# Attention, feed-forward and eight experts on one core: the experts' input split over two rounds per chunk, its sums on VectorE, part of the first expert's work on ScalarE

### What does this kernel compute?

```python
def _attn_ref(q, k, v):                      # q, k, v: 4 x 8 x 576 x 64
    scores = scale * np.matmul(q, k.transpose(0, 1, 3, 2))
    mask = (rel >= 0) & (rel < window)       # window 64
    scores = np.where(mask, scores, -1000000000.0)
    scores = scores - np.max(scores, axis=-1, keepdims=True)
    attn = np.exp(scores)
    attn = attn / (np.sum(attn, axis=-1, keepdims=True) + 1e-09)
    return np.matmul(attn, v).astype(np.float32)

def _moe_ref(x, w_in, w_out):                # x: 2304 x 512, d_ff 2048
    h = x @ w_in
    g = np.where(h > 0.0, h, alpha * (np.exp(np.minimum(h, 0.0)) - 1.0))
    return (g @ w_out).astype(np.float32)

def _moe2_ref(x, w_gate, w1, w2):            # 8 experts, F 1024
    logits = x @ w_gate
    logits = logits - logits.max()
    P = np.exp(logits)
    for _ in range(8):
        P /= P.sum(1, keepdims=True) + 1e-09
        P /= P.sum(0, keepdims=True) + 1e-09
        P *= N / E
    out = np.zeros((N, D), dtype=np.float32)
    for e in range(E):
        h = np.maximum(x @ w1[e], 0.0)
        ye = h @ w2[e]
        out += P[:, e:e + 1] * ye
    return out.astype(np.float32)
```

### Which lines change?

- The split of a chunk is spread over two windows: pieces 0 to 2 in the window that it was in (steps 3 to 5), pieces 3 to 6 in steps 1 and 2 of the next. The four sums of chunks 1 to 3 move from GpSimd to VectorE, just ahead of piece 3; those of chunk 0 stay on GpSimd, now at the end of window 14.
- The gate product goes in two parts of 24 matmuls, inside up steps 2 and 4; the logits are read at step 3 of the window, the maximum is found in window 18 instead of 17, and the eight normalizations run in windows 19 to 22 instead of 18 to 22.
- The ReLU of rounds 16 to 23 (expert 0) moves from VectorE to ScalarE, and so do 4 of 7 output accumulations of rounds 16 to 19, those that are plain copies from PSUM.
- Semaphore counts follow: the waits on `f_done`, `y_read` and `c_read` go through helpers that pick the engine that did the work.

```diff
-    XPREP = {0: {1: (CHUNKS - 1, 0), 3: (CHUNKS - 1, 1), 5: (CHUNKS - 1, 2)},
-             1: {0: (CHUNKS - 1, 3), 2: (CHUNKS - 1, 4), 4: (CHUNKS - 1, 5), 6: (CHUNKS - 1, 6)}}
-    XSUMS = {0: CHUNKS - 1}
     GATE_WINDOW = FF_ROUNDS - 2
+    XPREP = {w: {at: [] for at in range(STEPS)} for w in range(ROUNDS + 1)}
+    for at, w, p in ((1, 0, 0), (3, 0, 1), (5, 0, 2), (0, 1, 3), (2, 1, 4), (4, 1, 5), (6, 1, 6)):
+        XPREP[w][at].append((CHUNKS - 1, p))
     for c in range(CHUNKS):
-        XPREP[GATE_WINDOW + c] = {p: (CHUNKS + c, p) for p in range(STEPS)}
-        XSUMS[GATE_WINDOW + c] = CHUNKS + c
-    MAX_WINDOW = GATE_WINDOW + CHUNKS - 1
+        w = GATE_WINDOW + c
+        for p in range(3):
+            XPREP[w][3 + p].append((CHUNKS + c, p))
+        for at, p in ((1, 3), (1, 4), (2, 5), (2, 6)):
+            XPREP[w + 1][at].append((CHUNKS + c, p))
+    MAX_WINDOW = GATE_WINDOW + CHUNKS
     SCALE_WINDOW = FF_ROUNDS + HALVES * CHUNKS
-    SINK_HOPS = [(MAX_WINDOW + 1, 4)] + [(MAX_WINDOW + 2 + i // 2, 4 * (i % 2)) for i in range(SINKHORN_STEPS - 1)]
+    SINK_HOPS = [(MAX_WINDOW + 1 + i // 2, 4 * (i % 2)) for i in range(SINKHORN_STEPS)]
     P_HOP = (SCALE_WINDOW - 1, 2)
     assert SINK_HOPS[-1] < P_HOP
...
+
+
+        PLAIN = range(FF_ROUNDS, SCALE_WINDOW)
+        COPIED = range(FF_ROUNDS, FF_ROUNDS + CHUNKS)
+        COPY_STEPS = (0, 2, 3, 6)
+
+        def wait_f(engine, r, n):
+
+            if r in PLAIN:
+                engine.wait_ge(f_relu, 4 * (r - FF_ROUNDS) + n)
+            elif r < FF_ROUNDS:
+                engine.wait_ge(f_done, 4 * r + n)
+            else:
+                engine.wait_ge(f_done, 4 * (r - len(PLAIN)) + n)
+
+        def y_count(r, step):
+
+            n = STEPS * r - len(COPY_STEPS) * len([i for i in COPIED if i < r])
+            if r in COPIED:
+                return n + len([i for i in range(step + 1) if i not in COPY_STEPS])
+            return n + step + 1
+
+        def wait_y(engine, r, step):
+
+            if r in COPIED and step in COPY_STEPS:
+                engine.wait_ge(y_copied, len(COPY_STEPS) * (r - FF_ROUNDS) + COPY_STEPS.index(step) + 1)
+            else:
+                engine.wait_ge(y_read, y_count(r, step))
 
         block = ctx.enter_context(nc.Block())
...
                 pool.wait_ge(x_lo_done, n + 1)
                 if cc >= CHUNKS:
 
-                    pool.wait_ge(c_done, STEPS * (GATE_WINDOW + c) + 2)
+                    pool.wait_ge(c_done, STEPS * (GATE_WINDOW + c) + 5)
                 nc.gpsimd.tensor_tensor(a11, a11, a21, ALU.subtract).then_inc(x_added, 1)
                 pool.wait_ge(x_added, m + 1)
                 nc.gpsimd.tensor_tensor(a21, a21, a22, ALU.add).then_inc(x_added, 1)
...
                     weight_lo(g + 1, 0, 1)
                 if w >= 1:
                     pool.wait_ge(s_lo_done, STEPS * (w - 1) + STEPS)
-                if w in XSUMS:
-                    x_sums(XSUMS[w])
+                if w == 0:
+                    x_sums(CHUNKS - 1)
                 if g > 0 and c == 0:
...
+                if w == GATE_WINDOW:
+                    x_sums(CHUNKS)
 
...
-                    act.wait_ge(x_added, 4 * cc + (3, 1, 2, 4)[p - 3])
+                    done = (3, 1, 2, 4)[p - 3]
+                    if cc <= CHUNKS:
+                        act.wait_ge(x_added, 4 * cc + done)
+                    else:
+                        act.wait_ge(x_added_dve, 4 * (cc - CHUNKS - 1) + done)
                 if n >= 2:
                     act.wait_ge(x_stored[n % 2], 16 * (n // 2))
...
+            def relu(r, i):
+                if r not in PLAIN:
+                    return
+                quarter = (H11, H22, H21, H12)[i]
+                if i < 3:
+                    act.wait_ge(c_read, 3 * r + i + 1)
+                    nc.scalar.activation(hq(r, quarter), hq(r, quarter), ACT.Relu).then_inc(f_relu, 1)
+                else:
+                    act.wait_ge(c_done, STEPS * r + STEPS)
+
+                    act.wait_ge(s_lo_done, STEPS * (r - 1))
+                    nc.scalar.activation(pair2(hq(r, quarter)), c_banks(r, 6), ACT.Relu).then_inc(f_relu, 1)
+
+            def copy_y(r, step):
+                if r not in COPIED:
+                    return
+                quarter = (H11, H11, H21, H22, H22, H21, H12)[step]
+                c = r % CHUNKS
+                act.wait_ge(d_done, STEPS * r + step + 1)
+                if step == 0:
+
+                    act.wait_ge(x_lo_done, STEPS * (CHUNKS + c + 1))
+                nc.scalar.activation(yq(c, quarter), d_banks(r, step), ACT.Copy).then_inc(y_copied, 1)
 
 
             act.wait_ge(valued, UNITS)
...
                 if down:
                     hi(before, 4)
                     hi(before, 5)
+                    copy_y(before, 0)
                 x_piece(0)
                 weights(1)
                 if down:
                     hi(before, 6)
                 if up:
                     elu_exp(r, 0)
+                    relu(r, 0)
                     hi(r, 0)
                 x_piece(1)
                 weights(2)
                 if up:
                     snap_u2(r)
+                if down:
+                    copy_y(before, 2)
                 x_piece(2)
                 weights(3)
                 if up:
                     snap_p7(r)
+                if down:
+                    copy_y(before, 3)
                 x_piece(3)
                 weights(4)
-                if w == MAX_WINDOW + 1:
-                    act.wait_ge(shift_placed, 1)
-                    nc.scalar.activation(gate[:], gate[:], ACT.Exp, bias=gate_shift[0:TT, :]).then_inc(gate_exped, 1)
                 if up:
                     elu_exp(r, 1)
+                    relu(r, 1)
                 x_piece(4)
                 weights(5)
                 if up:
                     elu_exp(r, 2)
+                    relu(r, 2)
...
+                if w == MAX_WINDOW:
+                    act.wait_ge(shift_placed, 1)
+                    nc.scalar.activation(gate[:], gate[:], ACT.Exp, bias=gate_shift[0:TT, :]).then_inc(gate_exped, 1)
                 if up:
                     elu_exp(r, 3)
+                    relu(r, 3)
                 x_piece(6)
...
                 nc.vector.tensor_tensor(pair2(hq(r, quarter)), c_banks(r, step), pair2(hq(r, quarter)), ALU.add) \
                     .then_inc(c_read, 1)
 
+            def x_sums(cc):
+                c = cc % CHUNKS
+                a11, a12, a21, a22 = (yq(c, i) for i in range(4))
+                m = 4 * (cc - CHUNKS - 1)
+
+                dve.wait_ge(c_done, STEPS * (GATE_WINDOW + c) + 5)
+                dve.wait_ge(x_lo_done, STEPS * cc + 3)
+                nc.vector.tensor_tensor(a11, a11, a21, ALU.subtract).then_inc(x_added_dve, 1)
+                dve.wait_ge(x_added_dve, m + 1)
+                nc.vector.tensor_tensor(a21, a21, a22, ALU.add).then_inc(x_added_dve, 1)
+                dve.wait_ge(x_added_dve, m + 2)
+                nc.vector.tensor_tensor(a22, a22, a11, ALU.subtract).then_inc(x_added_dve, 1)
+                dve.wait_ge(x_added_dve, m + 3)
+                nc.vector.tensor_tensor(a12, a12, a22, ALU.subtract).then_inc(x_added_dve, 1)
+
             def act_f(r, i):
 
...
                 if r < FF_ROUNDS:
                     dve.wait_ge(elu_exped, 4 * r + i + 1)
-                    done = nc.vector.scalar_tensor_tensor(h, pair2(etmp[:, i % 2, :]), -1.0, src, ALU.add, ALU.max)
-                elif r < SCALE_WINDOW:
-                    done = nc.vector.tensor_scalar(h, src, 0.0, None, ALU.max)
+                    nc.vector.scalar_tensor_tensor(h, pair2(etmp[:, i % 2, :]), -1.0, src, ALU.add, ALU.max) \
+                        .then_inc(f_done, 1)
                 else:
...
-                    dve.wait_ge(f_done, 4 * r + 4)
-                    dve.sem_inc(c_read, 1)
+                    nc.vector.scalar_tensor_tensor(h, src, 0.0, weight, ALU.max, ALU.mult).then_inc(f_done, 1)
 
             def add_y(r, step):
+                if r in COPIED and step in COPY_STEPS:
+                    return
...
-                if first and step in (0, 2, 3, 6):
-                    done = nc.vector.tensor_copy(acc, d_banks(r, step))
-                else:
-                    dve.wait_ge(y_read, STEPS * r + step)
-                    if SCALE_WINDOW <= r < SCALE_WINDOW + CHUNKS:
...
-                done.then_inc(y_read, 1)
+                if r < CHUNKS and step in COPY_STEPS:
+                    nc.vector.tensor_copy(acc, d_banks(r, step)).then_inc(y_read, 1)
...
...
                 dve.wait_ge(sink_step, at + 3)
 
             def gate_work(w, at):
-                if at == 1 and GATE_WINDOW <= w <= MAX_WINDOW:
+                if at == 3 and GATE_WINDOW <= w < MAX_WINDOW:
                     c1 = w - GATE_WINDOW
                     nc.vector.tensor_copy(gate[:, :, c1 * CHUNK_TILES:(c1 + 1) * CHUNK_TILES],
```

(97 more changed lines are left out.)

33 lines of the change are left out of this document (18 added, 15 removed).

### What does the profiler show before the change?

The page is one execution under the profiler, slowest core; times in us unless marked ns, Lnnn a source line. Parts: engine busy times, 40 slices in busy tenths (PEclk is TensorE's granted clock), DMA queues, the critical chain, the costliest instruction groups (busy, mean ns, idle before and its releaser), DMA issues.

```text
span 2097.3 us, 40576 instructions
## 1 busy us (share of the span) xinstructions
PE 1990.7 (95%) x15000; PEld 1959.6 (93%) x15000; DVE 1628.3 (78%) x2431; ACT 873.4 (42%) x1675; POOL 669.1 (32%) x536
## 2 busy tenths in 40 slices
PE   6776999999888999999999999999999999999998
PEld 5655899999878999999999999999999999999998
DVE  5774887787566888988878878878888888788785
ACT  5664565655342323333333434324333333433324
POOL 6433223322333233442332232232332332333310
PEclk9997999999888999999999999999999999999999
DMA  7786766656567467666757667666666766667553
GB/s 151 174 219 245 278 202 202 212 196 213 207 228 252 159 205 242 212 216 216 228 193 234 217 203 233 204 224 212 216 213 206 235 215 208 213 218 229 190 182 102
DMA packets 191794, 440.51 MB, mean 210 GB/s; under 512 B 85872, under 2 KB 85872, under 8 KB 191600
## 3 DMA queue, kind: packets, MB, share of 16 engines
q1 hardware_dynamic: 191600, 437.92, 64.6%
HBM read 400.05 MB, written 37.82 MB: 209 GB/s over the span
## 4 chain that ended last, share of the span: by engine, by line
PE 76%; DVE 8%; issue 6%; POOL 4%; ACT 3%; DMA 1%; SPq 1%; DVEq 0%; ACTq 0%; POOLq 0%
PE ps L1089 24%; PE ps L1091 24%; PE ps L1093 24%; DVE ss L799 1%; DVE yacc L871 1%; DVE hb L845 1%; DVE hb L827 1%; DMA x_store<-pbx 1%; PE ps L1139 1%; PE ps L1041 1%; ACT etmp L664 1%; PE ps L1077 1%; POOL scratch L440 1%; ACT etmp L669 1%; PE ps L1055 1%
## 5 line engine op out<-in xcount | busy, mean ns | idle before, releaser
L1089 PE MATMUL ps<-xs,w1t 128*128 128x288 f32 x2240 | 667.1, 298 | 30.9 <-DVEq L857 11.7
L652 ACT ACTIVATE ss<-hb 128x576 fp32r<-128x576 f32 x560 | 371.5, 681 | 755.7 <-DVE hb L853 313.0
L1089 PE MATMUL ps<-ss,w2t 128*128 128x288 f32 x2240 | 666.8, 298 | 8.2 <-DVE yacc L871 7.3
L1091 PE MATMUL ps<-ss,w2t 128*128 128x288 f32 x2240 | 670.3, 299 | 0.0
L1093 PE MATMUL ps<-ss,w2t 128*128 128x288 f32 x2240 | 667.3, 298 | 0.0
L1091 PE MATMUL ps<-xs,w1t 128*128 128x288 f32 x2240 | 666.2, 297 | 0.0
L1093 PE MATMUL ps<-xs,w1t 128*128 128x288 f32 x2240 | 665.8, 297 | 0.0
L871 DVE TENSOR_TENSOR yacc<-ps,yacc 128x576 f32<-128x576 f32 x528 | 398.0, 754 | 153.1 <-PE ps L1093 151.0
L1089 PEld LDWEIGHTS ps<-xs,w1t 128*128 128x128 f32 x2240 | 426.7, 190 | 35.3 <-issue 30.6
L1089 PEld LDWEIGHTS ps<-ss,w2t 128*128 128x128 f32 x2240 | 426.9, 191 | 11.8 <-DVE ss L799 6.7
L799 DVE TENSOR_TENSOR ss<-hb,ss 128x576 fp32r<-128x576 f32 x560 | 421.8, 756 | 19.6 <-ACT ss L652 10.6
(11 more groups left out here) (91 smaller groups left out, 1528.5 us busy)
## 6 DMA issues: line engine op xcount, KB each, us to landing
xs<-x_store SPq DMA_DIRECT2D x560, 576.0 KB, 3.7
wraw<-moe_w_dram SPq DMA_DIRECT2D x32, 1024.0 KB, 6.8
x_store<-pbx SPq DMA_DIRECT2D x56, 576.0 KB, 3.7
pbx<-p_store SPq DMA_DIRECT2D x28, 288.0 KB, 4.2
scratch<-q_dram SPq DMA_DIRECT2D x32, 144.0 KB, 4.0
scratch<-k_dram SPq DMA_DIRECT2D x32, 144.0 KB, 4.2
scratch<-v_dram SPq DMA_DIRECT2D x32, 144.0 KB, 3.2
out_dram<-wraw SPq DMA_DIRECT2D x24, 192.0 KB, 2.5
```

The source lines that it names most:

```text
L652: nc.scalar.activation(ss[:, step, 0, :], hq(r, PIECE_HOME[p]), ACT.Copy).then_inc(s_hi_done, 1)
L1089: nc.tensor.matmul(bank, w_parts[:, step, 0, cols], hi, start=step in FRESH and kt == 0, stop=False, skip_group_check=True)
L1091: nc.tensor.matmul(bank, w_parts[:, step, 0, cols], lo, start=False, stop=False, skip_group_check=True)
```

### What were the times without the change?

| | us |
|---|---|
| median of 3 runs (lowest to highest) | 2100.0 (2097.92 to 2100.67) |
| time of the profiled execution | 2099.05 |
| its span in the trace | 2097.3 |
| TensorE matmul (PE) busy | 1990.7 (95%) |
| VectorE (DVE) busy | 1628.3 (78%) |
| ScalarE (ACT) busy | 873.4 (42%) |
| GpSimd (POOL) busy | 669.1 (32%) |

### What did the forecast say?

The prediction took TensorE to bound the kernel, at 22.4 us per undisturbed window. Gains of 30 us in windows 14 to 17, 14 in windows 18 to 22 and 4 from the clock sum to 48, giving 2052 us, range 2032 to 2078.

### What happened to the run time?

Run time went down by 1.7%.

| | before | after |
|---|---|---|
| median, us | 2100.34 | 2064.67 |
| lowest to highest, us (4 runs each) | 2097.92 to 2102.53 | 2063.0 to 2066.53 |
| span of the profiled execution, us | 2097.3 | 2061.2 |

The ratio is 0.9831, 95% interval 0.9814 to 0.9848: the kernel is 35.7 us faster.

The account below looks back on a forecast made before the run.

Parts of the forecast that it names:

- the larger part: Windows 14 to 17: some 45 us lost to VectorE waiting for the split's high parts; two thirds, 30 us, would go.
- my stretches: The forecast's nine windows from 510.5 to 797 us, 85 us lost against 9 x 22.4; windows 14 to 17 at 37 to 40.
- the 4 us for the clock: Gain of 4 us forecast from a granted clock that falls less often with shorter gate bursts.
- About 22 us are the gate product itself, which stays.: Of the 85 us lost in nine windows, about 22 us, 4 x 5.37, counted as gate product and unchanged.
- Of the 18 us lost in windows 18 to 22 I count 14 as won: Windows 18 to 22: VectorE loses ReLUs and copies, gains 9 us of sums; 14 of 18 us won.
- The way to the other side: Sums and pieces 3 to 6 stall TensorE 13 us more in each of windows 15 to 18: 2104 us; slower 0.06.

### Why was the prediction right, and where it was not?

The forecast was 2052 us with a range of 2032 to 2078 and 91% for faster; 2064.67 us is faster and inside, but only 35.7 of the 48 us forecast came, and the reason given for the larger part was the wrong one. That the sum for windows 14 to 17 came near was luck: two errors in it cancelled.

**The main cause: the gate product left up step 1.** In the kernel before, up step 1 is where TensorE waits for VectorE to finish the round before (2.86 us and 1.89 us in window 15). The gate product stood there, behind that wait: VectorE caught up during its 7.8 us and then had nothing to do for 6.15 us, since its next sum needs the whole of step 1. With the gate product put back into step 1 in one burst, the kernel after took 2091.0 us; with the same burst in step 2 it took 2067.3 us, so the place is worth 23.7 us there. VectorE's wait for TensorE ahead of that sum is 22.9 us in windows 14 to 17 of the kernel before, 2.1 us in the kernel after and 25.3 us with the product put back. With the gate product moved to step 2 on the kernel before (and the maximum and the normalizations where they are after), the time fell from 2100.2 to 2086.6 us and windows 14 to 17 from 154.1 to 130.9 us.

**How the place costs the time is only partly shown.** Two things come with it: VectorE's idle time, and a TensorE at the half clock for longer. Putting the burst back from step 2 into step 1 made windows 14 to 17 17.4 us longer in the profiled executions: TensorE was 10.7 us longer busy with the same matmuls (114.7 to 125.4, granted clock 0.93 to 0.87) and 6.6 us longer idle (7.9 to 14.5). From the kernel before to the kernel after it is 25.2 us of busy time and 10.4 us of idle time. The two can't be added up as separate prices, since a slower matmul can fill what would otherwise be a wait. How much it fills differed: with one burst instead of two in step 2, TensorE's busy time rose by 6.9 us and the windows by 4.0; with two bursts instead of one on the kernel before, the first still in step 1, both fell by 6.6 us. How the 23.7 us divide stays open, because no run kept the clock up with the product in step 1.

**"Some 45 us of windows 14 to 17 hang on VectorE waiting for the split, held up by the sums on GpSimd; two thirds go, 30 us."** The cause was wrong, and the sum came near by luck. Windows 14 to 17 took 154.1 us, 64.5 more than four undisturbed windows of 22.4 us. The gate product was 28.8 us of that, so 35.7 us were left and not 45 (my stretches didn't begin where the windows do: they run from 32.7 to 43.4 us, not from 37 to 40, and the ninth ends at 791.8 us and not at 797). After the change the same remainder is 11.9 us: this term gave 23.8 us, and 11.9 us more came from the gate product, which I had down as unchanged. Forecast for these windows were 34 us with the 4 us for the clock, measured 35.6. That the split wasn't the larger part is shown from two sides. With the gate product moved to step 2 on the kernel before, VectorE still waited 21.5 us for the high parts (24.7 before), and windows 14 to 17 were 23.2 us shorter. With the gate product put back into step 1 of the kernel after, this wait is 13.3 us, as in the kernel after, and the time is 2091.0 us. The sums back on GpSimd took 2066.2 us, no measurable loss. The spread alone on the kernel before took 2104.1 us, 0.19% more than without, though the wait fell to 15.6 us; but that run doesn't price the spread cleanly, since its sums on GpSimd, now at the end of the window, fall together with two sums of VectorE just ahead of step 1, which took some 1.96 and 1.84 us instead of 0.75, about 9 us more over four windows (the same slowing cost nothing measurable with the sums back on GpSimd in the kernel after). I had taken the largest line of the waits for the one that sets the time; the line that mattered stood beside it, 22.9 us of VectorE waiting for TensorE in four waits.

**"About 22 us are the gate product itself, which stays."** The term was too small and it didn't stay: it was 28.8 us, not 4 x 5.37, since the other three bursts ran at the half clock (7.82 us for 48 matmuls), and it is 17.0 us now (eight bursts of 2.12 us). I had read one burst, the only one that began at full clock.

**"4 us more from a clock that falls less often."** The granted clock rose from 0.82 to 1.00 over windows 14 to 17, much more than I had counted: TensorE's busy time there fell by 25.2 us with it. What it is worth by itself wasn't measured, for the reason given above; the second burst alone, which is what I had named as its cause, was worth 2.7 us in step 2, inside the intervals. The Trainium skill ("TensorE: Matmul & The Clock Gate", Part 1) lists two states, 1.2 GHz after idling and 2.4 GHz when busy. The trace agrees on the two levels, 0.50 and 1.00 in every stretch of 2 us that holds no transition; as to idling, the clock also fell where TensorE had not waited, behind the burst of 48 that began at 519.48 us in step 2 of window 14.

**"Of the 18 us lost in windows 18 to 22 I count 14 as won."** This is the term that cost the forecast its 12 us: windows 18 to 23 got 1.0 us longer. The loss there was 15.2 us to begin with (127.2 us for five windows). The relief of VectorE is real: ReLU and copies put back on it gave 158.7 us there instead of 151.0. But the change also brings work into these windows, and I had priced only what left VectorE. With only the gate product, the maximum and the normalizations moved, windows 18 to 23 rose by 7.3 us (150.0 to 157.2), 4.3 of them in window 18, where TensorE waits 5.2 us for the maximum. With ReLU and copies on ScalarE as well they fell by 10.8 us, to 146.5. With the spread, which leaves four pieces and the sums of the last chunk to window 18, the sums on VectorE and the second burst they came to 151.0, 4.5 us more. Together that is the 1.0 us measured. Most of what arrived is in window 18 (26.5 us before, 31.5 after); windows 19 to 23 did get shorter, from 123.5 to 119.4 us. The forecast had VectorE at about 20.5 us in a window with two normalizations, under the 22.4 us of an undisturbed one. It is busy for 17.7 to 21.1 us in windows 19 to 22, and they still take 23.6 to 24.7 us.

**The way to the other side** (sums and pieces 3 to 6 crowded at steps 1 and 2 stall TensorE by 13 us a window) didn't come: TensorE's longest wait in windows 15 to 18 is 3.2 us, and none of these windows has more than 4.9 us of idle time. The wait for a store that it named is in the trace: ScalarE waited for one nine times between 509 and 660 us, 16.4 us in all.

One way to lay out the 35.7 us is by the order in which the parts were added: gate product to step 2, 13.6 us; ReLU and copies to ScalarE, 12.0 us (2086.6 to 2074.6); spread, sums and second burst together, 9.9 us. Of these 9.9 us neither the sums nor the second burst could be measured by itself (1.5 and 2.7 us, inside the intervals); spread and sums together gave 7.3 us (2074.6 to 2067.3). So the spread and the sums paid with the gate product in step 2; whether the spread would pay with the product in step 1 and no sums on GpSimd in its way wasn't tried. The parts aren't additive: taken from the kernel after, the place is worth 23.7 us and ReLU and copies 8.4.

### What carries over to other kernels?

A small product that no other engine is waiting for is badly placed right behind a wait of TensorE for an engine with a backlog: the backlog empties while it runs, and then that engine waits for TensorE (here 23.7 us of 2091.0, for 48 small matmuls in each of four windows). Try it a step later, when results for that engine are in flight. When two lines of the waits have nearly the same size, look in the timeline at what the releasing engine did in those waits before giving one of them the price. A part tried alone on the old kernel and taken alone from the new one may give very different numbers.

### What did the runs show of the hardware?

GpSimd's sums slow VectorE while they run, and are slowed. In the kernel after, GpSimd sums chunk 0 from 532.8 to 540.0 us:

```profile
532.83 1.44 POOL L518 TENSOR_TENSOR yacc<-yacc 128x576 f32<-128x576 f32 x1
534.34 1.83 POOL L520 TENSOR_TENSOR yacc<-yacc 128x576 f32<-128x576 f32 x1
536.31 1.76 POOL L523 TENSOR_TENSOR yacc<-yacc 128x576 f32<-128x576 f32 x1
538.22 1.74 POOL L526 TENSOR_TENSOR yacc<-yacc 128x576 f32<-128x576 f32 x1
```

and VectorE meanwhile, with the same kind of instruction, and right after:

```profile
535.06 1.73 DVE L829 TENSOR_TENSOR pbx<-yacc,pbx 128x576 fp32r<-128x576 f32 x1 [0.18 <-ACT pbx L622]
536.72 1.98 DVE L882 TENSOR_TENSOR hb<-hb 128x576 f32<-128x576 f32 x1
538.73 1.85 DVE L886 TENSOR_TENSOR hb<-hb 128x576 f32<-128x576 f32 x1
540.50 0.74 DVE L875 TENSOR_TENSOR ss<-hb,ss 128x576 fp32r<-128x576 f32 x1
```

L882 has a median of 748 ns over its 80 instructions, and GpSimd's sums in window 15 of the kernel before, with VectorE idle for most of them, took 1.42 to 1.44 us. The Trainium skill says so too ("GPSIMD Engine Reference", 1. Specifications: GpSimd's SBUF interfaces are shared with VectorE, with contention for VectorE instructions that have two SBUF inputs); the trace agrees, with 1.98 us against 0.748 for an instruction with two SBUF inputs.

The first three of VectorE's instructions took 3.3 us more than 0.75 us each, and they stand ahead of the one (L938) that ended TensorE's wait of 3.03 us at step 1 of window 15. That they caused the whole wait isn't shown: TensorE waits 2.40 us at the same place in window 16, with the sums on VectorE. With all sums on GpSimd the same slowing stands at the start of window 16 as well (1.73, 1.95 and 1.84 us), at no loss of time that could be measured.

The clock didn't follow from the length of one wait. A wait of 3.03 us at step 1 of window 15 stands in the kernel after and in the one with ReLU and copies back on VectorE; the granted clock over the 8 us from there was 1.00 in the first and fell in the second. The kernel after:

```profile
540.00:544.00 4.00, 1.82 (x12) 1.61 (x12) 3.85 (x6) 2.00 (x4) 0.00 (x0) 1.00 0.72 258
544.00:548.00 4.00, 3.71 (x34) 3.74 (x34) 4.00 (x7) 3.31 (x6) 1.29 (x1) 1.00 0.47 147
```

The kernel with ReLU and copies on VectorE:

```profile
542.00:546.00 4.00, 2.60 (x11) 2.63 (x12) 3.86 (x6) 2.65 (x5) 0.00 (x0) 0.70 0.48 192
546.00:550.00 4.00, 4.00 (x33) 4.00 (x32) 3.87 (x7) 2.96 (x5) 1.30 (x1) 0.88 0.49 147
```
